# A fused attention and two MLPs on one core: VectorE's split work, GpSimd's sums and the folded copies take other places in steps 0 to 7

**Trace summary.** The page is one execution under the profiler, slowest core; times in us unless marked ns, Lnnn a source line. Parts: engine busy times, 40 slices in busy tenths (PEclk is TensorE's granted clock), DMA queues, the critical chain, the costliest instruction groups (busy, mean ns, idle before and its releaser), DMA issues.

```text
span 1049.4 us, 12519 instructions
## 1 busy us (share of the span) xinstructions
PE 1041.3 (99%) x4602; PEld 862.9 (82%) x4602; DVE 895.1 (85%) x1456; ACT 545.4 (52%) x924; POOL 47.6 (5%) x65
## 2 busy tenths in 40 slices
PE   9999999999999999999999999999999999999998
PEld 8878888888888888888888888888888888888886
DVE  4889999889989889898888889888888888888785
ACT  6766666565656656565554434344344434434333
POOL 4222100000000000000000000000000000000000
PEclk9999999999999999999999999999999999999999
DMA  9700021131220320223543010001002002000000
GB/s 368 272 28 23 20 99 40 66 114 43 75 94 31 105 86 39 96 75 130 165 165 100 1 40 40 1 9 70 1 1 79 1 1 79 1 1 31 9 1 40
DMA packets 30157, 69.26 MB, mean 66 GB/s; under 512 B 2960, under 2 KB 11408, under 8 KB 30096
## 3 DMA queue, kind: packets, MB, share of 16 engines
q1 hardware_dynamic: 29520, 66.89, 17.8%
q10 hardware_dynamic: 576, 1.57, 0.4%
HBM read 44.58 MB, written 23.87 MB: 65 GB/s over the span
## 4 chain that ended last, share of the span: by engine, by line
PE 92%; DVE 2%; DMA 2%; SPq 2%; ACT 1%; issue 1%; DVEq 0%
PE ps L520 31%; PE ps L522 30%; PE ps L521 30%; DMA k_sb<-in_k 2%; SPq L336 1%; SPq L338 1%; PE ps L505 0%; DVE g_lo L846 0%; ACT z L749 0%; DVE w_lo L846 0%; PE ps L489 0%; DVE s_f L925 0%; DVE h L1035 0%; ACT w_hi L727 0%; DVE u L964 0%
## 5 line engine op out<-in xcount | busy, mean ns | idle before, releaser
L772 ACT ACTIVATE g_hi<-u 128x502 fp32r<-128x502 f32 x384 | 239.8, 624 | 319.6 <-DVE u L971 174.9
L520 PE MATMUL ps<-g_hi,wo_hi 128*128 128x502 f32 x768 | 298.8, 389 | 0.7 <-DVE g_lo L846 0.7
L522 PE MATMUL ps<-g_hi,wo_lo 128*128 128x502 f32 x768 | 298.6, 389 | 0.0
L521 PE MATMUL ps<-g_lo,wo_hi 128*128 128x502 f32 x768 | 298.6, 389 | 0.0
L846 DVE TENSOR_TENSOR g_lo<-u,g_hi 128x502 fp32r<-128x502 f32 x384 | 260.0, 677 | 15.9 <-ACT g_hi L772 10.7
L520 PE MATMUL ps<-x_hi,w_hi 128*128 128x502 f32 x672 | 261.9, 390 | 1.9 <-DVE h L1035 1.7
L522 PE MATMUL ps<-x_hi,w_lo 128*128 128x502 f32 x672 | 261.3, 389 | 0.0
L521 PE MATMUL ps<-x_lo,w_hi 128*128 128x502 f32 x672 | 261.2, 389 | 0.0
L520 PEld LDWEIGHTS ps<-g_hi,wo_hi 128*128 128x128 f32 x768 | 144.3, 188 | 31.4 <-DVE g_lo L846 1.6
L522 PEld LDWEIGHTS ps<-g_hi,wo_lo 128*128 128x128 f32 x768 | 144.3, 188 | 29.8
L521 PEld LDWEIGHTS ps<-g_lo,wo_hi 128*128 128x128 f32 x768 | 144.3, 188 | 29.7
(11 more groups left out here) (98 smaller groups left out, 705.8 us busy)
## 6 DMA issues: line engine op xcount, KB each, us to landing
x_raw<-in_v SPq DMA_DIRECT2D x12, 502.0 KB, 5.2
y_dram<-y_sb SPq DMA_DIRECT2D x12, 502.0 KB, 2.8
x_raw<-y_dram SPq DMA_DIRECT2D x12, 502.0 KB, 3.8
out_y<-y_sb SPq DMA_DIRECT2D x12, 502.0 KB, 2.8
q_sb<-in_q SPq DMA_DIRECT2D x10, 512.0 KB, 14.1
k_sb<-in_k SPq DMA_DIRECT2D x8, 512.0 KB, 16.2
wo_raw<-in_w_out SPq DMA_DIRECT2D x16, 256.0 KB, 2.7
w_dram<-w_hi SPq DMA_DIRECT2D x8, 448.0 KB, 3.8
```

The lines of the kernel that those rows point to most:

```text
L520: nc.tensor.matmul(dst, w_hi, m_hi, start=first, stop=False, skip_group_check=True)
L521: nc.tensor.matmul(dst, w_hi, m_lo, start=False, stop=False, skip_group_check=True)
L522: return nc.tensor.matmul(dst, w_lo, m_hi, start=False, stop=final, skip_group_check=True)
L772: nc.scalar.activation(g_hi[i][:, :], u[:, i, 0:TB], ACT.Copy).then_inc(g_hi_ready[i], 1)
```

**Starting point.**

| what | before |
|---|---|
| median of three runs | 1051.25 us |
| profiled execution, its own time | 1051.28 us |
| its span in the trace | 1049.4 us |
| TensorE matmul busy | 1041.3 us (99%) |
| VectorE busy | 895.1 us (85%) |
| ScalarE busy | 545.4 us (52%) |
| GpSimd busy | 47.6 us (5%) |
| TensorE's granted clock | 0.999 of full speed |

**Computes.**

```python
qn = q / (np.linalg.norm(q, axis=1, keepdims=True) + 1e-06)
kn = k / (np.linalg.norm(k, axis=1, keepdims=True) + 1e-06)
s = kn.transpose(0, 2, 1) @ qn / tau          # 256 x 256
a = softmax(s)                                # over the last axis, 1e-09 added to the sum
x = (v @ a).reshape(6016, 256)
h = x @ w_in                                  # 256 -> 2048
x = (h * np.clip(h + 3.0, 0.0, 6.0) / 6.0) @ w_out
h = x @ w2_in
return (np.maximum(h, 0.0) ** 2) @ w2_out
```

**Modification.** VectorE: `low_wo(0)` moves from the end of the first pairs' split to a place behind the first block sum. In the loop, `low_z` and `low_wo(s + 1)` of steps 1 to 6 move from behind to ahead of `low_part(s - 1, G12)`. ScalarE: `high_wo(0)` moves from the end to a place behind the first high part, and in step 0 the copies of `z22` and `z12` move from behind to ahead of `high(s, G22)`; `z22` then waits for the seventh fold alone. GpSimd: its waits for `p7_done` (TensorE's last product into the second bank) become waits for `g_ready[G11]` (VectorE's first gate of the step), seven ahead of the sums of steps 0 to 6 and the one ahead of `w2_pair_sums`.

```diff
--- before.py
+++ after.py
@@ -454,32 +454,32 @@
             low_wi(3, 4)
 
 
-            pool.wait_ge(p7_done, 1)
+            pool.wait_ge(g_ready[G11], 1)
             z_half_sum(0, S3)
-            pool.wait_ge(p7_done, 2)
+            pool.wait_ge(g_ready[G11], 2)
...
                 if 1 <= uu <= 4 and p in (1, 5):
-                    pool.wait_ge(p7_done, s + 1)
+                    pool.wait_ge(g_ready[G11], s + 1)
                     w2_pair_sums(2 * (uu - 1) + (p == 5))
 
         @block.tensor
@@ -734,6 +734,7 @@
             act.wait_ge(aw_done, 1)
             nc.scalar.activation(a11_f32[:, :], ps[:, 0, :], ACT.Copy, scale=row[:, 0:1]).then_inc(a11_copied, 1)
             high_aw(A11, ps[:, 0, :], row[:, 0:1])
+            high_wo(0)
             high_sum(S3, 1)
             act.wait_ge(aw_done, 3)
             nc.scalar.activation(a22_f32[:, :], ps[:, 3, :], ACT.Copy, scale=row[:, 1:2]).then_inc(a22_copied, 1)
@@ -743,7 +744,6 @@
             high_aw(A12, ps[:, 2, :], row[:, 1:2])
             high_sum(S2, 3)
             high_sum(S4, 4)
-            high_wo(0)
 
             def copy_z(dst, bank, m):
                 nc.scalar.activation(dst[:, :], ps[:, 4 + bank, :], ACT.Copy, scale=row[:, m:m + 1]).then_inc(z_copied, 1)
@@ -825,11 +825,12 @@
                         relu(s, G22, h22[:, :])
                         act.wait_ge(h21_ready, s + 1)
                         relu(s, G21, h21[:, :])
+                    if s == 0:
+                        act.wait_ge(aw_done, 7)
+                        copy_z(z22, 3, 1)
+                        act.wait_ge(aw_done, 8)
+                        copy_z(z12, 2, 1)
                     high(s, G22)
-                if s == 0:
-                    act.wait_ge(aw_done, 8)
-                    copy_z(z22, 3, 1)
-                    copy_z(z12, 2, 1)
                 if p == 0 and uu >= 1:
                     copy_y(uu - 1, 1)
 
@@ -929,6 +930,7 @@
             dve.wait_ge(aw_done, 2)
             dve.wait_ge(a11_copied, 1)
             block_sum(S3, 1, 0, ALU.subtract, a11_f32[:, :]).then_inc(s_ready, 1)
+            low_wo(0)
             low_sum(S3, 2)
             dve.wait_ge(a22_copied, 1)
             block_sum(S1, 1, 0, ALU.add, a22_f32[:, :]).then_inc(s_ready, 1)
@@ -943,7 +945,6 @@
             block_sum(S4, 2, 1, ALU.subtract, s_f32[:, S2 - S1, :]).then_inc(s_ready, 1)
             low_aw(A12, 5, 2, 1)
             low_sum(S4, 7)
-            low_wo(0)
 
             def low_z(h, sums):
                 cols = slice(h * 256, (h + 1) * 256)
@@ -1016,6 +1017,10 @@
                         block_sums(uu + 1, p)
                     for c in x_blocks(s):
                         low_x(uu + 1, c)
+                    if z_part(s):
+                        low_z(*z_part(s))
+                    if 1 <= s < PAIRS - 1:
+                        low_wo(s + 1)
                 if s >= 1:
                     low_part(s - 1, G12)
                 if s < NS:
@@ -1024,10 +1029,6 @@
                         low_wo2(n)
                     elif what:
                         low_w2(n, what == "sums")
-                    if z_part(s):
-                        low_z(*z_part(s))
-                    if 1 <= s < PAIRS - 1:
-                        low_wo(s + 1)
                     gate(s, G11, ps[:, BA, 0:TB])
                     dve.wait_ge(p7_done, s + 1)
                     nc.vector.tensor_tensor(u3[:, :], ps[:, BB, 0:TB], e1[:, :], ALU.add).then_inc(u3_ready, 1)
```

More of the change, by code:

```diff
@@ L463, in _ @@
             z_half_sum(0, S4)
-            pool.wait_ge(p7_done, 3)
+            pool.wait_ge(g_ready[G11], 3)
             pool.wait_ge(z_split, 4)
@@ L469, in _ @@
             z_half_sum(1, S2)
-            pool.wait_ge(p7_done, 4)
+            pool.wait_ge(g_ready[G11], 4)
             z_half_sum(1, S4)
             block_sum(1, T1)
-            pool.wait_ge(p7_done, 5)
+            pool.wait_ge(g_ready[G11], 5)
             block_sum(1, T3)
-            pool.wait_ge(p7_done, 6)
+            pool.wait_ge(g_ready[G11], 6)
             block_sum(1, T2)
-            pool.wait_ge(p7_done, 7)
+            pool.wait_ge(g_ready[G11], 7)
             block_sum(1, T4)
```

**After the run.** The kernel needs nearly the same time, 0.23% less.

The kernel after takes 1048.74 us, the median of runs from 1048.62 to 1049.54 us; beside it the kernel before took 1051.43 us. The ratio is 0.9977, with a 95% interval from 0.9969 to 0.9984: 0.23% or about 2.4 us faster, from 1.7 to 3.3 us by the interval; the two medians differ by 2.69 us. In some executions the kernel before was in a slow state at about 1078 us (one of the twelve here, five of the 21 beside two of the experiments), and the ratios leave these out.

The account below looks back on a forecast made before the run. The prediction took TensorE, busy for 99% of the span, to bound the kernel. It summed 1.8 us from step 1 and 0.5 us from step 0 to 2.3 us, giving 1048.9 us, in a range of 1048.3 to 1050.3.

Parts of the forecast that it names:

- Some 2.7 us against a gap of 1.7: Step 1: filled idle time, unstretched low parts and earlier copies give some 2.7 us, so TensorE's 1.7 us gap closes.
- 1.8 us in all: Step 1: TensorE's gap closes, and with it the tenth or two of slow restart behind it, 1.8 us gained.
- So nothing more is gained: Steps 2 to 7: TensorE has no waits of size, so no further gain, and the gain isn't given back.
- I count 0.5 us: Step 0: wo_hi and wo_lo, about 0.6 us each, leave the path to the first products' sums; 0.5 us gained.
- main term: Step 1: closing TensorE's gap before the last product, with the slow restart behind it, gains 1.8 us.
- the two larger chances: Whole kernel: faster by over 0.2% was given 0.55, within 0.2% was given 0.40.
- The strongest way to the other side: Stretched wo_lo delays step 0; late low_part of G12 holds TensorE about 1 us per step 1 to 4; 1053.5 us; slower 0.05.

**Why the prediction held, and where it was off.**

**The cause.** The change gains because it closes one gap of TensorE, 1.93 us counted from the last product of step 0 to that of step 1 (12.13 us before, 10.20 us after). That product needs a hidden tile which VectorE makes behind the first gate of the step, and VectorE came to the gate late. Four kernels put numbers to it. With the first gate 10.10 us behind the last product of step 0 the way took 12.13 us; with GpSimd's waits alone changed, 9.01 and 11.04; with VectorE's loop order alone, 8.19 and 10.25; with the copies alone, 7.91 and 10.19. Where TensorE waits, the product starts 2.03 us behind the gate (76.65 to 78.68 us before, 75.17 to 77.20 us with GpSimd's waits alone). TensorE's own work on the way is 10.2 us, so what brings the gate forward comes off the way until the gate stands at about 8.17 us (10.20 less 2.03), and nothing beyond.

**"Some 2.7 us against a gap of 1.7."** The prediction said that VectorE idled 0.69 us, that GpSimd's sum stretched two of its low parts by about 0.5 us each, and that the copies held up step 1 by about 1 us: three parts of the change bring VectorE forward, more in all than the gap can take. This held. With GpSimd's waits alone changed the two low parts went from 1.63 to 1.09 us and from 1.22 to 0.68 us; with the copies alone the first of these two started 1.10 us sooner behind the last product of step 0. With all three the first gate came 2.48 us sooner (10.10 to 7.62 us), and VectorE then waited 0.18 us for ScalarE. The runs add what the prediction did not say: the loop order alone took 1049.05 us and the copies alone 1049.08 us, so each closes the gap alone, since each also gets VectorE's low parts out of the way of GpSimd's sum, and they do not add up. GpSimd's waits alone gave 1.09 us of the way; loop order and copies without them took 1048.89 us.

**"1.8 us in all" for step 1.** This was the gap and the slow restart behind it. Measured were 1.93 us to the last product of step 1 and 0.10 us of restart, 2.03 us.

**"So nothing more is gained" in steps 2 to 7.** The prediction saw no waits of size there. Two late starts of TensorE, at 89.33 and 109.83 us, had cost about 0.1 us each and went too. VectorE's loop order alone removed both; GpSimd's waits alone removed neither.

**"I count 0.5 us" for the pair wo_hi and wo_lo in step 0.** The pair is the split of the first `wo` weights, a high part on ScalarE and a low part on VectorE, which the change takes from the end of the first split to an earlier place. This term failed. Step 0 got 0.06 us shorter; with the pair put back it was 0.08 us longer, and the time 1048.85 us. The prediction named the cause, a stretch beside GpSimd's splits, but took next to nothing off for it. The stretched low part took 1.35 us, and the low part behind it started 0.56 us later than before (0.50 us counted from the first fold), which took back nearly all that leaving the end had freed. With the same low part in an idle place ahead of the first gate, step 0 was 0.51 us shorter; that kernel took 1048.40 us, which the timed runs alone can't tell from 1048.74.

**The sum.** Predicted were 2.3 us as 1.8 and 0.5. Counted from the first fold to the last matmul the traces show 2.30 us: 2.03 in step 1, 0.2 in the two late starts, 0.06 in step 0. That the total agrees so closely is luck: a term 0.44 us too large stood against one 0.23 us too small and 0.2 us not counted. The mechanism of the main term was right. The medians differ by 2.69 us. Of this, about 0.2 us can be the kernel before, which took 1051.43 us here and 1051.20 us in 31 runs beside the experiments, and some the start of the first fold, which stood anywhere from 49.61 to 50.08 us in eight traces; the rest isn't settled. The ratio's interval, 1.7 to 3.3 us, holds both figures, and it spans the line of 0.2% on which the two larger chances, 0.55 and 0.40, were divided.

**The strongest way to the other side.** The prediction's rival was that the low parts of G12, behind up to 2.9 us of extra work, would hold TensorE. They did not: in step 1 the low part of G12, now behind that work, was done at 73.98 us and the matmuls that use it start at 75.39 us. The extra work, unstretched, took 1.6 us (71.70 to 73.31), and part of it went into the 0.69 us in which VectorE had idled.

**What to carry to other kernels.**

Where one engine is busy throughout and has a single gap, that gap is the most that closing it can give, and parts that each bring the late engine forward do not add up: find how much sooner the late instruction must come, and take the cheapest part that gives it. When an instruction is moved into another engine's idle time, look at what runs beside it in the new place, not only at whether there is room. Measure stages from an event inside the kernel, since the start of the first fold, which none of the changes here touches, moved by 0.47 us between traces.

**What the runs showed of the hardware.**

VectorE's instruction with two inputs in SBUF does not slow down in proportion beside GpSimd's; the traces fit an instruction that is held until GpSimd's ends. In step 0 of the kernel after, wo_lo (0.68 us when alone) began at 54.97 us, GpSimd's split ended at 55.76 (53.35 + 2.41), and wo_lo ended at 56.32, 0.56 us later. The wo_lo of step 1 in the kernel before began at 75.51 us, GpSimd's sum ended at 76.18 (75.38 + 0.80), and wo_lo ended at 76.73, 0.55 us later. This is also seen farther on in the timeline of the kernel after:

```profile
96.03 1.28 POOL L391 TENSOR_TENSOR t_sb<-x_raw 128x502 f32<-128x502 f32 x1
96.47 0.67 DVE L1037 TENSOR_TENSOR h<-u,ps 128x502 f32<-128x502 f32 x1
...
97.06 0.80 DVE L847 TENSOR_TENSOR g_lo<-u,g_hi 128x502 fp32r<-128x502 f32 x1
```

GpSimd's end is at 97.31 us and g_lo's at 97.86 us, again 0.55 us later, though g_lo overlapped it by 0.25 us only. The three overlapped by 0.79, 0.67 and 0.25 us and took 0.67, 0.54 and 0.12 us longer than alone, each time 0.12 or 0.13 us less than the overlap; a fixed share of speed would not give this. h, which reads one input from `ps`, ran fully beside GpSimd's instruction in its usual 0.67 us. The other order was seen too: with the loop order alone changed, g_lo had begun first, took its 0.68 us, and GpSimd's sum took 1.11 us in place of 0.74.

The Trainium skill, page "SBUF — State Buffer", section "Who interferes with whom", says: "A DVE instruction with two SBUF inputs contends with a GpSimd instruction that reads SBUF"; by the same page's section "SBUF: two separate sides" whichever of the two starts first holds the shared ports for the whole instruction. The traces agree, with 0.55 or 0.56 us from GpSimd's end to VectorE's in three places, and with GpSimd held in the fourth.
